# Two ScalarE tasks of the attention heads moved between other exponentials, and the wait for the last results moved to SyncE

### What is the reference?

```python
B, H, S, D = 2, 8, 768, 64
mask = q_bucket[:, :, :, None] == k_bucket[:, :, None, :]      # 6 bits: sign of x @ proj
scores = np.where(mask, D ** -0.5 * (q @ k.T), -1e9)
attn = np.exp(scores - scores.max(-1, keepdims=True))
attn = attn / (attn.sum(-1, keepdims=True) + 1e-9)
x = attn @ v                                                   # then 1536 tokens x 512
h = x @ w_in; solu = h * softmax(h); x = layer_norm(solu) * g_ln @ w_out
out[t] = gate[t] * eom[t, e] * relu(x[t] @ w1[e]) @ w2[e]      # e = argmax(x[t] @ w_gate)
```

### What was edited?

Three edits. `high_parts` of pair p goes from the end of even head 2p-4 to odd head 2p-3, between the exponentials of key tiles 0 and 1. `weights_scaled` goes from behind the exponentials of key tile 2 to the place between those of key tiles 1 and 2. The waits for the last scatters of results go from GpSimd's queue, where each stood behind its scatter, to the end of SyncE's.

```diff
@@ block.sync, its end
                 for j in range(4):
                     sp.wait_ge(w_ready, 4 * e + j - 3)
                     weights(e, j)
+
+            when = rare_slots(sp)
+            for s in range(SLOTS - RARE - 2, SLOTS):
+                with when(s):
+                    sp.wait_ge(e_out[s % 2], 16 * (s // 2 + 1))
@@ block.scalar
             for h in range(HEADS):
                 weights_of(h, 0, 0)
                 weights_of(h, 0, 1)
+                if h % 2 == 1 and h // 2 + 2 < PAIRS:
+                    high_parts(h // 2 + 2)
                 weights_of(h, 1, 0)
                 weights_of(h, 1, 1)
+                weights_scaled(h)
                 weights_of(h, 2, 0)
                 weights_of(h, 2, 1)
-                weights_scaled(h)
                 if h == HEADS - 1:
                     act.wait_ge(s_rows0, 16 * (HEADS - 1))
                 weights_high(h)
@@
                 for kt in (3, 4, 5):
                     weights_of(h, kt, 0)
                     weights_of(h, kt, 1)
-                if h % 2 == 0 and h // 2 + 2 < PAIRS:
-                    high_parts(h // 2 + 2)
                 if h >= HEADS - 3 and h < HEADS - 1:
@@ block.gpsimd, its end
             for s in range(SLOTS):
                 with when(s):
                     put(s, s % 2)
-                    if s >= SLOTS - RARE - 2:
-                        pool.wait_ge(e_out[s % 2], 16 * (s // 2 + 1))
```

### What does the profiler show before the change?

How to read it: one execution, slowest core, us unless ns; L and a number is a source line. 1 busy time by engine, 2 the same in 40 slices (tenths; PEclk the granted TensorE clock), 3 DMA queues, 4 the chain that set the end, 5 groups by cost and what they waited for, 6 DMA issues and landing times.

```text
span 632.4 us, 9795 instructions
## 1 busy us (share of the span) xinstructions
PE 579.3 (92%) x2896; PEld 436.5 (69%) x2897; DVE 393.0 (62%) x626; ACT 290.9 (46%) x446; POOL 229.4 (36%) x164
## 2 busy tenths in 40 slices
PE   2779999999999999999999999877999999999983
PEld 0556565566556556788888888766888888888862
DVE  2747788887788845645555667774646565664420
ACT  1245645456555453433443625633546445455310
POOL 4267879788797785100001302110010010001010
PEclk9998999999999999999999999979999999999997
DMA  6698485957768930699200102556664665572100
GB/s 185 161 244 223 118 226 141 244 160 227 192 159 233 311 118 1 213 371 356 96 0 1 67 18 92 201 193 230 201 224 164 206 247 189 184 232 100 33 6 33
DMA packets 49146, 104.32 MB, mean 165 GB/s; under 512 B 7501, under 2 KB 10445, under 8 KB 49104
## 3 DMA queue, kind: packets, MB, share of 16 engines
q1 hardware_dynamic: 41536, 91.57, 46.9%
q10 hardware_dynamic: 5328, 5.91, 3.7%
q0 software_dynamic: 2240, 6.31, 2.6%
HBM read 52.15 MB, written 32.62 MB: 134 GB/s over the span
## 4 chain that ended last, share of the span: by engine, by line
PE 79%; DVE 8%; ACT 3%; issue 3%; DMA 2%; SPq 2%; ACTq 1%; POOL 0%; DVEq 0%; POOLq 0%
PE PS L539 9%; PE PS L725 5%; PE PS L727 5%; PE PS L726 5%; PE PS L666 5%; PE PS L527 5%; PE PS L668 5%; PE PS L667 5%; PE PS L507 4%; PE PS L528 4%; PE PS L612 3%; DVE at_rec L836 3%; PE PS L570 3%; PE PS L572 3%; PE PS L614 3%; PE PS L613 3%
## 5 line engine op out<-in xcount | busy, mean ns | idle before, releaser
L1245 ACT ACTIVATE at_PT<-PS 128x384 f32<-128x384 f32 x192 | 84.7, 489 | 87.0 <-PE PS L528 86.3
L1511 POOL TENSOR_TENSOR at_acc<-at_acc,at_PT 128x768 f32<-128x768 f32 x64 | 108.1, 1689 | 11.1 <-ACT at_PT L1245 5.2
L815 DVE TENSOR_REDUCE sb_nm<-PS 128x1 f32<-128x768 f32 x96 | 89.6, 949 | 25.7 <-PE PS L507 22.8
L1175 DVE TENSOR_TENSOR at_W<-at_raw,at_W 128x2048 f32 (+1 forms) x28 | 63.0, 2288 | 42.5 <-ACT at_W L1334 42.2
L1570 POOL DMA_INDIRECT out<-at_yb,sb_to x16 | 15.8, 986 | 188.8 <-DVE at_yb L1187 188.8
L527 PE MATMUL PS<-at_A,at_B 102*128 102x384 f32 x192 | 75.2, 392 | 4.6 <-ACT at_PT L1245 4.6
L539 PE MATMUL PS<-at_PT,at_V 128*64 128x385 f32 x384 | 68.5, 489 | 6.1 <-DVE at_xT L847 4.8
L1334 ACT ACTIVATE at_W<-at_raw 128x2048 f32 (+1 forms) x32 | 59.8, 1907 | 23.1 <-issue 23.1
L528 PE MATMUL PS<-at_A,at_B 128*128 128x384 f32 x192 | 67.3, 351 | 0.0
L507 PE MATMUL PS<-at_B,at_A 76*128 76x384 f32 x192 | 58.0, 391 | 6.8 <-DMA at_B<-at_HB 4.8
L836 DVE RECIPROCAL at_rec<-at_rec 128x128 f32<-128x128 f32 x48 | 42.9, 926 | 34.1 <-ACT at_rec L1251 34.1
(11 more groups left out here) (168 smaller groups left out, 1092.0 us busy)
## 6 DMA issues: line engine op xcount, KB each, us to landing
at_raw<-w SPq DMA_DIRECT2D x32, 1024.0 KB, 6.0
rows_by_expert<-at_blank SPq DMA_DIRECT2D x5, 2570.0 KB, 24.0
rows_by_expert<-at_empty SPq DMA_DIRECT2D x4, 1542.0 KB, 7.4
at_A<-at_H SPq DMA_DIRECT2D x32, 192.0 KB, 2.7
rows_by_expert<-at_empty SPq DMA_DIRECT2D x11, 514.0 KB, 4.7
at_B<-at_H SPq DMA_DIRECT2D x28, 192.0 KB, 3.7
at_stg<-w_solu SPq DMA_DIRECT2D x16, 256.0 KB, 4.3
at_XS<-rows_by_expert ACTq DMA_DIRECT2D x16, 256.0 KB, 2.6
```

What stands on the lines that cost most here:

```text
L815: dve.tensor_reduce(nm[:, col:col + 1], slot(h, j), AX.XY, ALU.max, negate=True).then_inc(s_nm, 1)
L1245: fn(PT[:, kt, g, 0:HALF], PS[:, STB + g, 0:HALF], ACT.Exp, scale=SCALE).then_inc(s_exp, 1)
L1511: pool.tensor_tensor(total, PT[:, 0, :, 0:HALF] if kt == 1 else total, PT[:, kt, :, 0:HALF], ALU.add).then_inc(s_acc, 1)
```

### What were the times without the change?

| | |
|---|---|
| time, median of 3 runs | 636.93 us |
| the profiled execution's own time | 634.21 us |
| its span | 632.4 us |
| TensorE busy (matmuls) | 579.3 us (92%) |
| VectorE busy | 393.0 us (62%) |
| ScalarE busy | 290.9 us (46%) |
| GpSimd busy | 229.4 us (36%) |
| mean granted clock of TensorE | 0.983 |

### What was expected?

The prediction took each head to end by VectorE's chain from scaling through the copy of the sums and reciprocals to TensorE's value product. Its terms, -2.8 + 3.0 - 1.1 - 0.8 = -1.7 us, gave 635.0 us, range 632.3 to 638.6.

### Faster or slower?

Faster: a run takes 0.79% less time than it did.

The changed kernel took 632.03 us (median of 7 runs, 628.55 to 632.53) against 636.93 us (median of 7, 635.21 to 638.18) for the kernel before: 4.9 us less, ratio 0.9921 with a 95% interval of 0.9903 to 0.994. The predicted range began at 632.3 us.

The account below looks back on a forecast made before the run.

Parts of the forecast that it names:

- The even heads: Attention, even heads and 13: moved scaling starts the copy of the sums about 0.4 us earlier; seven heads, 2.8 us gained.
- The odd heads: Attention, odd heads: high parts between exponentials make the copy of the sums some 0.6 us later; 3.0 us lost.
- The strongest way to the other side: Attention, six odd heads: displaced exponentials hold TensorE the full 1.25 us each, 7.5 us instead of 3.0; about 640 us.
- Head 1: Attention, head 1: one tile goes ahead of the high parts' wait for a DMA; about 1.1 us gained.
- The end: Kernel's end: with SyncE waiting, GpSimd passes four unused slots while the last scatter's transfer runs; 0.8 us gained.
- its own terms for the copy in odd heads: Attention, odd heads: 1.58 us of high parts fill two 0.33 us waits and the scaling's gain; copy some 0.6 us later.

### Why was the prediction right in direction and too small?

The kernel became faster because each even head of the attention, and the heads behind the pairs, lost most of a wait of TensorE for VectorE: moving the scaling in front of the last exponentials before the sums cut the even heads 2 to 10 from 13.76 to 13.26 us, head 12 from 12.97 to 12.48 us and head 13 from 12.97 to 12.47 us. With that move alone the kernel took 632.84 us against 635.81 us. Moving the high parts alone made it slower, 637.98 us against 635.81 us, but together the two took 632.29 us against 635.5 us, and the whole change 632.09 us in the same comparison and 632.03 us against 636.93 us in the first. So the two moves of ScalarE carry the gain, most of it the scaling. What the high parts add beside it is not clear in the time: the ratio to the kernel before was 0.9953 (0.9934 to 0.9972) with the scaling moved alone and 0.9944 (0.9924 to 0.9965) with both.

Point by point:

- **The even heads (forecast -2.8 us).** Right mechanism, a little too small. Five even heads lost 0.50 us each, heads 12 and 13 0.49 and 0.50 us, head 14 0.24 us (11.76 to 11.52 us): -3.7 us. TensorE's wait in front of the value product (exponentials times v) fell from 0.68 to 0.18 us. I had the copy of the sums, the start of VectorE's chain, 0.4 us earlier; it came 0.63 us earlier (4.47 to 3.84 us into the head), since in its new place the scaling delays the next exponential by only 0.17 us (it starts 1.38 instead of 1.21 us behind the one before), and VectorE's attended values came 0.5 us earlier (9.72 to 9.23 us). The exponential behind the scaling starts 0.62 us after it (103.29 and 103.91 us in odd head 5). The Trainium skill (ScalarE: Activation LUTs, What ACT_TABLE_LOAD costs) says that back-to-back activations overlap by about 93 ns; here a row of 0.74 us and a start 0.62 us later give 0.12 us.
- **The odd heads (forecast +3.0 us).** This is the step that failed. It said that the high parts, now between exponentials, bring the copy of the sums some 0.6 us later, and that VectorE's chain has no slack, since the value product waited only 0.18 us: 5 x 0.6 = 3.0 us lost. Odd heads grew from 13.41 to 13.48 us, 5 x 0.07 = 0.4 us.

  The step held the odd head to be bounded by that chain alone and did not ask what else the move would shift. Before, TensorE waited 0.86 us in front of the sums of the exponentials: GpSimd's low parts, which follow the high parts, ran into VectorE's small maxima (1.23 us instead of 0.17 us) and so held the hash bits for which the sums wait. The move starts the low parts behind the maxima, and that wait went; in its place came one of 0.86 us for the displaced exponentials at key tile 2. The kernel before with nothing changed but the low parts held until those maxima are done had odd heads of 12.96 us and took 633.46 us against 635.81 us, so the old wait had cost 0.45 us per head. Against these 12.96 us the changed kernel's 13.48 us are 0.52 us more: the forecast price was nearly right in size, in part by luck (the copy of the sums came only 0.38 us later than in that run, 4.46 to 4.84 us), and 0.45 us of it were paid by a wait that the forecast put at nothing.

  The slack was inside the chain: between the second and third reciprocal VectorE takes a maximum that had waited 0.21 us for TensorE's scores, so although the copy of the sums came 0.33 us later than in the kernel before (4.51 to 4.84 us into the head), the attended values came only 0.08 us later (10.15 to 10.23 us).
- **The strongest way to the other side (about 640 us)** was that the displaced exponentials hold TensorE for their full 1.25 us in six odd heads. They did hold it, by 0.86 us, and without the scaling's move they made an odd head 13.98 us, 1.02 us more than the 12.96 us of a head free of the old wait, so the price was not far off. What it left out is that the old wait of the same size went, and that the scaling's move gives 0.50 us of it back (13.98 to 13.48 us).
- **Head 1 (forecast -1.1 us, from letting one tile go ahead of the wait for a DMA in front of the high parts).** Near in the mean, but only visible over several traces, since the DMA that the high parts wait for lands at other times in each: from head 0's first exponential to head 2's it takes 31.20 to 33.76 us in five traces with the high parts behind head 0 (mean 32.26 us), and 30.17 to 31.99 us in five with the high parts moved (mean 30.81 us), -1.4 us. The first trace of the changed kernel, taken alone, shows +0.5 us.
- **The end (forecast -0.8 us, from SyncE waiting for the last scatters of results instead of GpSimd).** Not shown. SyncE's wait alone gave 636.83 us against 635.81 us; with both moves, 632.09 us with it and 632.29 us without. From the last scatter's issue to the end it takes 8.06 to 9.10 us with GpSimd waiting and 7.44, 8.81 and 8.83 us with SyncE. The 7.44 us belong to an execution whose last products had a mean granted clock of 0.72 in place of 0.82 and ended some 1.5 us later in their slot, without the end being later by that. What sets the end of the span stays open.

The sum with measured sizes is -3.7 + 0.4 - 1.4 + 0 = -4.7 us, against medians of -4.9 us and -3.4 us in two comparisons; the median of the kernel before itself was 636.93, 635.81, 636.25 and 635.5 us in four, so the time does not tell the sum to better than about 1 us. The forecast sum was -1.7 us; 2.6 of the 3.0 us between them are the odd heads. Two small slips in the forecast change nothing: its own terms for the copy in odd heads give 1.58 - 2 x 0.33 - 0.4 = 0.5 us and not 0.6 us, and 636.93 - 1.7 is 635.2 us and not 635.0 us.

On the blocking of VectorE by GpSimd the Trainium skill (SBUF — State Buffer, Who interferes with whom) says that a VectorE instruction with two SBUF inputs contends with a GpSimd instruction that reads SBUF, and that the port pair which the two share is an exclusive lock. This case agrees: the maxima read the same SBUF tile for both inputs, started at 102.84 us inside the low parts and ended at 104.07 us, 0.02 us after them. The same section says that an instruction with at most one SBUF input, outside the 2-port modes, does not contend; the hash bits, which read PSUM, took 0.68 us beside running low parts (start at 102.14 us, changed kernel) and 0.67 us when these were nearly done (start at 103.99 us, before).

### What carries over to other kernels?

When a task is moved to another place in an engine's queue, follow also what waits for it: here the high parts drew GpSimd's low parts along, and the 0.45 us per head gained by that paid for most of the 0.52 us that the two moves cost such a head. Price a move by all the waits of the affected stretch in order, not by the last wait of the chain alone: a wait that grows upstream is free as long as a later wait in the same stretch shrinks by as much. And judge two edits together before dropping one: the high parts alone cost 2.2 us, and beside the scaling they cost nothing that the time shows, while the two heads that stalled on a DMA in the one trace with the scaling alone (14.21 and 15.06 us in place of 13.26 us) have no like in four traces with both.

### What was not expected of the hardware?

An instruction of 128x6 elements took 1.23 us instead of 0.17 us, and this cost a head of 13.4 us 0.45 us. From the first eviction of the second stage to the first scatter of results, the same instructions took about 191.3, 192.65 or 194.1 us: three levels, whichever kernel, the kernel before itself at 191.30 and 194.06 us. Where the changed kernel took 1.35 us more, TensorE's granted clock was 0.50, the lower of its two levels (1.2 GHz), from 428 to 431 us, after TensorE had stood still for 1.34 and then 1.51 us, and products took 0.63 us; in the first trace of the kernel before, TensorE stood still for 0.31 and 1.51 us there, the clock stayed at 1.00 and the same products took 0.39 us. One trace against one trace would have shown 1.8 us of a gain of more than 3 us.
